# One core of a rational-and-bilinear transformer tail: half of the W3 tiles turned by VectorE instead of TensorE

### Which function is being tuned?

```python
attn = clustered_attention(q, k, v, centroids)          # x: 1536 tokens x 512
h = x @ w_in                                            # 512 x 2048
P = a[0] + a[1]*h + a[2]*h*h + a[3]*h*h*h
Q = 1.0 + abs(b[0])*abs(h) + abs(b[1])*h*h
x = (P / (Q + 1e-06)) @ w_out                           # 2048 x 512
a = x @ w1                                              # w1, w2: 512 x 1024
b = x @ w2
h = a * b @ w3                                          # w3: 1024 x 1024
out = h @ w_out2                                        # 1024 x 512, called w4 in the kernel
```

### What was edited?

W3 has 16 halves, n = 0 to 15. Halves 2 to 9 (tiles 1 to 4) are no longer transposed by TensorE. Their tiles are loaded by DMA in an order of 32 x 32 blocks, each quarter of the partitions getting another quarter of the columns, and VectorE's transpose, which turns each 32 x 32 block in place, then completes the transposition into a new SBUF tile W3T. Halves 0, 1 and 10 to 15 are transposed by TensorE as before. Since the transposed rows now stand in another order on the partitions, W4 is loaded in the same order (4 transfers instead of 1), and so are the columns of the plain W3 tiles (4 transfers a tile, in runs of 128 bytes). VectorE turns two halves in the last rational steps, four just after the rests of halves 0 and 1, and two in folding steps 3 and 4. The rests of the first pair of w1 and w2 blocks (1024, 512 and 256 elements a partition) go from GpSimd to VectorE, in steps 8, 9 and 14. The high part and the rest of a folded tile are made in odd steps, one step later in the program than before, and the activation sums are spread over the steps by another table.

```diff
@@ -139,6 +139,8 @@
         with ExitStack() as phase:
 
             W4RAW = ph("W4RAW", [P, 2, NF2, DM], F32)
+            ph("GAP_W3", [P, 4, FF2], F32)
+            W3T = ph("W3T", [P, 2, NF2, DM], F32)
         with ExitStack() as phase:
 
             AB = ph("AB", [P, NF2, T], F32)
@@ -253,6 +255,7 @@
         y_sum = sem("y_sum")
         y_sum_hi = sem("y_sum_hi")
         y_sum_lo = sem("y_sum_lo")
+        w3_turned = sem("w3_turned")
         ft_ready = sem("ft_ready")
         ft_hi = sem("ft_hi")
         ft_free = sem("ft_free")
@@ -464,7 +467,7 @@
                     nc.scalar.copy(x_chunk(0, m, c)[:, parted(c, m)], psum[:, 4 + m, parted(c, m)]).then_inc(y_hi, 1)
 
             def split_w4_hi(i):
-                act.wait_ge(ld_w4, 16)
+                act.wait_ge(ld_w4, 64)
                 if i % 4 == 0:
                     act.wait_ge(out_done, 2 * NF + 3 + i // 4)
                 nc.scalar.copy(W4[:, 1, i, :], W4RAW[:, 0, i, :]).then_inc(w4_hi, 1)
@@ -540,6 +543,8 @@
                 if n < LAST - 1:
                     cubic_end(dve, n)
                 quotient(dve, n - 1)
+                if LAST - 3 <= n < LAST - 1:
+                    turn_w3(dve, n - LAST + 5)
             cubic_end(dve, LAST - 1)
             newton_first(dve, LAST - 1)
             newton_second(dve, LAST - 1)
@@ -547,6 +552,8 @@
             g_rest_last(dve)
             for n in range(2):
                 w3_rest(dve, n)
+            for n in range(4, 8):
+                turn_w3(dve, n)
             y_rest(NCH - 1)
 
 
@@ -609,13 +616,29 @@
 
 
         FOLDS = 2 * NF2
+        TURNED = range(2, 10)
+
         def later_loads(sp):
 
             sp.wait_ge(out_done, 2 * NF + 2)
-            sp.dma_start(W4RAW[:, 0], w4.rearrange("(j p) m -> p j m", p=P)).then_inc(ld_w4, 16)
+            for g in range(4):
+                sp.dma_start(W4RAW[g * QUAD:(g + 1) * QUAD, 0],
+                             w4[g * 2 * P:(g + 1) * 2 * P].rearrange("(j c) m -> c j m", c=QUAD)).then_inc(ld_w4, 16)
+
+            def load_plain(i):
+                for g in range(4):
+                    sp.dma_start(W3R[:, i % 4, :].rearrange("p (j x c) -> p j x c", x=4, c=QUAD)[:, :, g, :],
+                                 w3[i * P:(i + 1) * P, g * 2 * P:(g + 1) * 2 * P].rearrange("p (j c) -> p j c", c=QUAD)).then_inc(ld_w3[i % 4], 16)
+
+            def load_blocks(i):
+                for g in range(4):
+                    sp.dma_start(W3R[g * QUAD:(g + 1) * QUAD, i % 4, :].rearrange("p (x n) -> p x n", x=4),
+                                 w3[i * P:(i + 1) * P, g * 2 * P:(g + 1) * 2 * P].rearrange("(x r) n -> r x n", x=4)).then_inc(ld_w3[i % 4], 16)
+
             sp.wait_ge(out_done, 2 * NF + 6)
-            for i in range(4):
-                sp.dma_start(W3R[:, i, :], w3[i * P:(i + 1) * P, :]).then_inc(ld_w3[i], 16)
+            for i in range(1, 4):
+                load_blocks(i)
+            load_plain(0)
             def load_pair(f):
 
                 if f >= 2:
@@ -627,8 +650,12 @@
                                  src[:, f * P:(f + 1) * P].rearrange("(k p) n -> p k n", p=P)).then_inc(ld_w12[f % 2], 16)
 
             for i in range(4, 8):
-                sp.wait_ge(ft_ready, 2 * (i - 4) + 2)
-                sp.dma_start(W3R[:, i % 4, :], w3[i * P:(i + 1) * P, :]).then_inc(ld_w3[i % 4], 16)
+                if i == 4:
+                    sp.wait_ge(ft_ready, 2)
+                    load_blocks(i)
+                else:
+                    sp.wait_ge(w3_turned, 2 * (i - 4))
+                    load_plain(i)
                 if i == 4:
                     load_pair(0)
                     load_pair(1)
@@ -701,7 +728,7 @@
 
             return RAWF[:, f % 2].rearrange("p (x j) n -> p x j n", j=2)
 
-        SUMS_STEP = (0, 0, 2, 3, 1, 2, 1, 1, 1, 3, 1, 3, 2, 3, 1, 4)
+        SUMS_STEP = (0, 0, 2, 1, 2, 0, 2, 1, 0, 1, 3, 2, 4, 3, 2, 5)
 
         def sums_of(n):
 
@@ -760,7 +787,7 @@
         def transpose_w3(pe, n):
             i, half = n // 2, n % 2
             if half == 0:
-                pe.wait_ge(ld_w3[i % 4], 16 * (i // 4 + 1))
+                pe.wait_ge(ld_w3[i % 4], 64 * (i // 4 + 1))
             if n < 2:
                 pe.wait_ge(g_ready, LAST - 3 + n)
             else:
@@ -770,19 +797,34 @@
                                            W3R[:, i % 4, (half * 4 + j) * P:(half * 4 + j + 1) * P], IDENT)
             last.then_inc(ft_ready, 1)
 
+        def w3_part(n):
+
+            return W3T[:, (n - 2) // 4, 4 + (n - 2) % 4, :] if n in TURNED else psum[:, n % 2, :]
+
+        def turn_w3(dve, n):
+
+            i, half = n // 2, n % 2
+            dve.wait_ge(ld_w3[i % 4], 64 * (i // 4 + 1))
+            dve.wait_ge(out_done, 2 * NF + (8 if n < 6 else 10))
+            nc.vector.transpose(w3_part(n).rearrange("p (j x r) -> p j x r", j=4, x=4),
+                                W3R[:, i % 4, :].rearrange("p (x j c) -> p j x c", x=4, j=8)[:, 4 * half:4 * half + 4]).then_inc(w3_turned, 1)
+
         def round_w3(act, n):
 
-            act.wait_ge(ft_ready, n + 1)
+            if n in TURNED:
+                act.wait_ge(w3_turned, n - 1)
+            else:
+                act.wait_ge(ft_ready, n + 1 if n < 2 else n - 7)
             if n >= 2:
                 act.wait_ge(fold_done, n - 1)
-            nc.scalar.copy(WT[:, n % 2, 0, :], psum[:, n % 2, :]).then_inc(ft_hi, 1)
+            nc.scalar.copy(WT[:, n % 2, 0, :], w3_part(n)).then_inc(ft_hi, 1)
 
         def w3_rest(dve, n):
 
             dve.wait_ge(ft_hi, n + 1)
             if n == 1:
                 dve.wait_ge(g_lo, LAST - 3)
-            nc.vector.tensor_tensor(WT[:, n % 2, 1, :], psum[:, n % 2, :], WT[:, n % 2, 0, :].bitcast(F32),
+            nc.vector.tensor_tensor(WT[:, n % 2, 1, :], w3_part(n), WT[:, n % 2, 0, :].bitcast(F32),
                                     ALU.subtract).then_inc(ft_free, 1)
 
         def bilinear_products(pe, mm):
@@ -802,7 +844,7 @@
 
             for n in range(FOLDS):
                 fold(n)
-                if n + 2 < FOLDS:
+                if TURNED.stop <= n + 2 < FOLDS:
                     transpose_w3(pe, n + 2)
             pe.wait_ge(acc_free, NCH * KT)
 
@@ -1002,8 +1044,8 @@
 
             for n in range(2, FOLDS):
                 round_w3(act, n)
-                if n % 2 == 0:
-                    fold_hi(n // 2 - 1)
+                if n % 2 == 1:
+                    fold_hi((n - 3) // 2)
                 if n == 6:
                     pair_hi(0)
                 if n == 7:
@@ -1224,12 +1266,26 @@
 
             for n in range(2, FOLDS):
                 w3_rest(dve, n)
-                if n % 2 == 0:
-                    fold_rest(dve, n // 2 - 1)
+                if n % 2 == 1:
+                    fold_rest(dve, (n - 3) // 2)
+                if n in (3, 4):
+                    turn_w3(dve, n + 5)
                 if n == 5:
                     pair_sums(0)
+                if n == 8:
+                    dve.wait_ge(w12_hi, 1)
+                    nc.vector.tensor_tensor(SW[:, 0, 1, A11:A22 + 1], pair_blocks(0), SW[:, 0, 0, A11:A22 + 1].bitcast(F32),
+                                            ALU.subtract).then_inc(w12_lo, 1)
+                if n == 9:
+                    dve.wait_ge(w12_hi, 2)
+                    nc.vector.tensor_tensor(SW[:, 0, 1, S1:S2 + 1], SX, SW[:, 0, 0, S1:S2 + 1].bitcast(F32),
+                                            ALU.subtract).then_inc(w12_lo, 1)
                 if n == 10:
                     pair_last(0)
+                if n == 14:
+                    dve.wait_ge(w12_hi, 3)
+                    nc.vector.tensor_tensor(SW[:, 0, 1, S4], RAWF[:, 0, 0:2, :], SW[:, 0, 0, S4].bitcast(F32),
+                                            ALU.subtract).then_inc(w12_lo, 1)
                 sum_rests(n - 2)
                 for at in sums_of(n):
                     sum_step(at)
@@ -1312,9 +1368,6 @@
                 pool.wait_ge(mid_added, 2 * n + 1)
                 nc.gpsimd.tensor_tensor(MID[:, 1, :], MID[:, 1, :], MID[:, 2, :], ALU.add).then_inc(mid_added, 1)
 
-            pair_lo(0)
-            sums_lo(0)
-            last_lo(0)
             for f in range(NF2):
                 add_middle(f, 0)
                 if f + 1 < NF2:
```

### What did one profiled run look like?

One profiled execution on the slowest core, in us unless ns is written; L12 is line 12 of the kernel. 1 busy time (PEld: TensorE's weight loads), 2 busy tenths in 40 slices (PEclk: granted clock), 3 DMA queues, 4 the chain that ended last, 5 costly groups with the idle time before them and its releaser, 6 DMA issues.

```text
span 735.4 us, 13339 instructions
## 1 busy us (share of the span) xinstructions
PE 725.8 (99%) x5091; PEld 605.8 (82%) x5091; DVE 536.0 (73%) x863; ACT 433.3 (59%) x770; POOL 357.2 (49%) x266
## 2 busy tenths in 40 slices
PE   8899999999999999999999999999999999999998
PEld 7667777777767788888888888887889999999898
DVE  7988888888855577678676786775876555577983
ACT  4367767666646888877766677773443333234542
POOL 5168787887875647742222223440204466553032
PEclk9999999999999999999999999999999999999999
DMA  8335545546321452000000031103111011000111
GB/s 164 85 85 130 143 121 147 150 115 155 101 56 36 118 163 69 1 1 0 1 1 0 1 112 65 53 19 96 58 30 29 29 30 29 29 1 15 44 58 58
DMA packets 67023, 47.79 MB, mean 65 GB/s; under 512 B 30544, under 2 KB 59408, under 8 KB 66960
## 3 DMA queue, kind: packets, MB, share of 16 engines
q1 hardware_dynamic: 66176, 46.75, 23.3%
q10 hardware_dynamic: 784, 0.20, 0.1%
HBM read 28.35 MB, written 3.15 MB: 43 GB/s over the span
## 4 chain that ended last, share of the span: by engine, by line
PE 92%; DVE 3%; SPq 2%; ACT 1%; issue 1%; DMA 1%; POOL 0%; DVEq 0%; ACTq 0%
PE psum L1449 90%; DVE psum L1984 1%; PE psum L1454 1%; PE psum L769 1%; DVE MROW L1984 1%; SPq L1388 1%; DVE OPS L1919 1%; DMA BQS<-NMT 1%; SPq L1371 0%; DVE psum L1952 0%; SPq L1348 0%; ACT P L1761 0%; PE psum L1527 0%; POOL G L573 0%; DVE psum L1959 0%
## 5 line engine op out<-in xcount | busy, mean ns | idle before, releaser
L573 POOL TENSOR_TENSOR G<-TT,G 128x512 fp32r<-128x512 f32 x47 | 61.1, 1301 | 150.0 <-ACT G L452 150.0
L2149 POOL TENSOR_TENSOR PSUMS<-PSUMS,P 128x768 f32<-128x768 f32 x64 | 108.3, 1692 | 17.2 <-ACT P L1761 9.1
L1761 ACT ACTIVATE P<-psum 128x768 f32<-128x768 f32 x96 | 76.3, 809 | 45.8 <-PE psum L1449 45.3
L1984 DVE TENSOR_REDUCE psum<-psum 128x1 f32<-128x768 f32 x90 | 86.4, 960 | 19.0 <-PE psum L1449 18.0
L1449 PE MATMUL psum<-G,WSPLIT 128*128 128x512 f32 x360 | 86.8, 390 | 0.3 <-POOL G L573 0.3
L1449 PE MATMUL psum<-XT,WSPLIT 128*128 128x512 f32 x360 | 86.5, 389 | 0.0
L500 DVE SCALAR_TENSOR_TENSOR HH<-UU,ABSB,psum 128x512 f32<-128x512 f32 x48 | 35.9, 747 | 69.0 <-ACT TT L430 68.9
L1449 PEld LDWEIGHTS psum<-G,WSPLIT 128*128 128x128 f32 x360 | 67.4, 188 | 15.2 <-POOL G L573 0.9
L1449 PEld LDWEIGHTS psum<-XT,WSPLIT 128*128 128x128 f32 x360 | 67.6, 188 | 14.0
L1449 PE MATMUL psum<-P,V 128*32 128x194 f32 x1536 | 76.0, 332 | 0.1
L1449 PE MATMUL psum<-XT,SW 128*128 128x384 f32 x384 | 71.7, 334 | 0.0
(11 more groups left out here) (169 smaller groups left out, 1496.0 us busy)
## 6 DMA issues: line engine op xcount, KB each, us to landing
W3R<-in_moe_w SPq DMA_DIRECT2D x8, 512.0 KB, 3.7
RAWF<-in_moe_w SPq DMA_DIRECT2D x16, 256.0 KB, 3.1
RAWQK<-in_q SPq DMA_DIRECT2D x16, 192.0 KB, 3.2
BQS<-OPS SPq DMA_DIRECT2D x16, 192.0 KB, 3.2
OPS<-OPS SPq DMA_DIRECT2D x16, 192.0 KB, 4.0
V<-in_v SPq DMA_DIRECT2D x16, 192.0 KB, 2.6
XT<-XH SPq DMA_DIRECT2D x64, 48.0 KB, 2.3
XT<-XL SPq DMA_DIRECT2D x64, 48.0 KB, 2.0
```

Source lines behind the costliest of these rows:

```text
L573: nc.gpsimd.tensor_tensor(G[:, n % 2, 1, :], TT[:, n % 4, :], G[:, n % 2, 0, :].bitcast(F32), ALU.subtract).then_inc(g_lo, 1)
L1761: nc.scalar.activation(P32[:, (2 * u + n) % 4, :, 0:QS].rearrange("p (x y) n -> p x y n", x=2), score_banks(u, n).rearrange("p x (y n) -> ...
L1984: nc.vector.tensor_reduce(rows[:, n:n + 1], maxima_banks(u, n), AX.XY, ALU.max).then_inc(sm_free, 1)
L2149: nc.gpsimd.tensor_tensor(total, P32[:, (2 * u) % 4, :, 0:QS] if n == 1 else total, P32[:, (2 * u + n) % 4, :, 0:QS], ALU.add).then_inc(p_ ...
```

### How fast was the old version?

| | |
|---|---|
| time, median of 3 runs | 738.47 us (738.21 to 739.19) |
| the profiled execution's own time | 737.22 us |
| its span in the trace | 735.4 us |
| granted TensorE clock | 1.00 |
| TensorE matmuls busy | 725.8 us (99%) |
| VectorE busy | 536.0 us (73%) |
| ScalarE busy | 433.3 us (59%) |
| GpSimd busy | 357.2 us (49%) |
| the folds | about 503.2 to 554.0 us of the span |

### Did it help?

Change in run time: -0.65%.

The changed kernel took 733.97 us (median of 6 runs, 732.59 to 734.62) against 738.53 us before (738.21 to 739.19). The ratio is 0.9935, 95% interval 0.9922 to 0.9948: faster by 0.65%, 4.8 us by the ratio (3.8 to 5.8). The forecast of 735.3 us had the direction, but the time lies 0.2 us under the low end of its range, and the gain is nearly half as large again as the 3.2 us of the forecast.

What follows compares the result with a forecast made beforehand. The prediction took TensorE to bound the kernel in the folds. From 738.5 us it took 3.5 us for transposes and added 0.3 us for folds held back by VectorE: 735.3 us, range 734.2 to 737.0 us.

Steps and rivals of the forecast that it cites:

- the sum of terms: Whole kernel: 738.5 us less 3.5 us of transposes plus 0.3 us for folds held back gives 735.3 us.
- TensorE's relief: In the folds: transposes of eight halves leave TensorE, nothing is added to it, and 3.5 us should reach the end whole.
- 8 x 0.44 = 3.5 us for the transposes: In the folds: four transposes add 0.44 us to TensorE's chain, and eight halves lose theirs, 3.5 us.
- chain free of waits: In the folds before the change: the chain that ended last is TensorE alone, without a wait, into the products.
- The allowance of 0.3 us: In the folds: 0.3 us added to the time for folds where VectorE's queue holds a rest back.
- VectorE would keep up, with over 1 us to spare: In the folds: at a pitch of 2.77 us, over 1 us is left before TensorE would starve.
- rounding and rest of 1.3 us: In each fold: ScalarE's rounding and VectorE's rest together take about 1.3 us of the 2.77 us pitch.
- the lost waits on folded tiles: In the folds: VectorE loses waits on folded tiles copied in even steps; no size given.
- GpSimd falls quiet: In the folds: GpSimd, busy during stretched VectorE instructions before, falls quiet; no size given.
- The way to the other side: Tiles 5 to 7 or W4 late, or VectorE behind in steps 12 to 14: about 740.5 us; slower had chance 0.05.

### Why the forecast had the direction and not the size

**Main cause.** TensorE was the bound in the folds and still is, and the change takes eight groups of four transposes off it. With four transposes put back behind each of the eight folds and all else as changed, nine folds took 28.36 us instead of 24.49 us and the kernel 737.74 us instead of 733.97 us (0.9996 of the time before instead of 0.9935). So 3.87 of the 4.33 us that the folds became shorter are TensorE's transposes. The other 0.47 us (rounded) are small waits of the kernel before, which the new order of VectorE's work removes (folded tiles copied in odd steps, another table of sums, the first pair's rests on VectorE): with that order alone the folds took 50.29 us instead of 50.76 us. The order is worth far more as the condition of the gain: the turns in the order of before took 738.36 us (ratio to before 0.9999, interval 0.9990 to 1.0008), the new order without the turns 738.14 us (1.0003, 0.9991 to 1.0014), and only both together 733.97 us (0.9935).

**The step that failed: the sum of terms.** The direction and the mechanism, TensorE's relief, came true; the sizes didn't. The forecast took 8 x 0.44 = 3.5 us for the transposes and took 0.3 us off for folds that VectorE would hold back, 3.2 us in all. Three terms were mis-sized:

- A group of four transposes costs 0.48 us, not 0.44 us. The chain of waits puts 0.44 us to the transposes and 2.77 us to the twelve matmuls behind them, but twelve matmuls with no transposes ahead take 24.49 / 9 = 2.72 us. The pitch with transposes is 3.21 us, and it is the difference of pitches that is freed. With one transpose a fold put back the nine folds took 25.68 us: 0.15 us for one and 0.48 us for four, thus about 0.11 us each and 0.04 us once. This is 0.37 us over eight groups.
- The kernel before already lost 0.47 us to rests that came late, 0.21 of it at the last fold, where the weight load waited 0.34 us for the WT rest. The forecast called its chain free of waits, since the chain shows those folds as TensorE's own.
- The allowance of 0.3 us wasn't needed: TensorE waits for no WT rest after the change.

Together 0.37 + 0.47 + 0.3 = 1.1 us, and 3.2 + 1.1 = 4.3 us, what the folds became shorter. That alone gives 734.2 us, the low end of the range. The medians differ by 0.2 us more; no term accounts for that, and it is small against the spread of the changed kernel's runs (732.59 to 734.62 us).

**VectorE would keep up, with over 1 us to spare.** That came true: the WT rest of each of folds 2 to 8 ended about 1.1 us before its fold began. But the reason given, rounding and rest of 1.3 us within a fold of 2.7 us, is not sufficient. The forecast did name the lost waits on folded tiles, without a term for them, and they are what it turns on. The same turns in the order of before gained nothing: 738.36 us, with the folds at 50.79 us. The margin is set by what stands in VectorE's queue ahead of the rest. In the order of before a folded tile's rest, made in even steps, waited for the very fold whose end also releases the next rounding; VectorE idled until then and did its sums afterwards, and the next WT rest came 3.5 us after that fold's end. In odd steps it needs no fold beyond the one that the rounding ahead of it has waited for: VectorE's waits for folded tiles, 8.2 us in the folds before, are gone, and the sums fill that time. With only the folded tiles copied in even steps again, the changed kernel took 742.19 us and TensorE waited seven times for a WT rest, 0.4 to 1.6 us each. The other parts of the order matter too, the table of sums and the rests taken off GpSimd; what the table alone is worth was not measured.

**GpSimd falls quiet: named, and put at nothing.** The forecast mentioned it without a term. With only the first pair's rests back on GpSimd the kernel took 737.30 us, 3.8 us above the changed kernel by the ratios to before (0.9987 and 0.9935). While GpSimd made those rests, the rest of a sum took 2.75 us instead of 0.55 us and a sum 1.51 us instead of 0.56 us, both with their inputs in SBUF and both ahead of a WT rest in VectorE's queue, which so came late. Moving the rests off GpSimd was a condition of the gain. The turns add a second exposure, which that kernel didn't meet: once a half is turned into SBUF, its WT rest reads two SBUF tiles, and with the turns in the order of before one such rest was stretched from 0.69 us to 2.09 us while GpSimd subtracted 1024 elements. In the kernel before the rest read PSUM and WT, and it ran in 0.69 us under the same GpSimd instruction (523.85 to 526.28 us):

```profile
524.70 0.69 DVE L785 TENSOR_TENSOR WT<-psum,WT 128x512 fp32r<-128x512 f32 x1 [0.69 <-ACT WT L778]
525.31 1.38 DVE L1080 TENSOR_TENSOR TX<-YS,TX 128x384 fp32r<-128x384 f32 x1
```

The instruction behind it, with both inputs in SBUF, was stretched, to 1.38 us from 0.55 us. The Trainium skill, page "SBUF — State Buffer", section "Who interferes with whom", says that a VectorE instruction with two SBUF inputs contends with a GpSimd instruction that reads SBUF, and that one with at most one SBUF input outside the two-port modes does not; the trace agrees, 2.09 us against 0.69 us. So moving a tile from PSUM to SBUF made its reader one that GpSimd can hold up.

**The way to the other side** named late DMAs and VectorE falling behind, at 740.5 us. The new loads brought the packets from 67,023 to 84,863, and nothing waited for W3 or W4. VectorE falling behind was a real danger, which the odd steps avert: with folded tiles copied in even steps the changed kernel took 742.19 us.

### What carries over to other kernels?

When work is moved off the engine that bounds a stage, price it by the difference of the pitches with and without it, and not by the share that the chain of waits gives it. Then look at the in-order queue that feeds that engine: put work that waits for the latest result one step later, behind work that can run, or the waits can take back all that the shorter pitch gives, as they did here (738.36 us with the turns in the old order). A tile that moves from PSUM to SBUF changes who its readers collide with.

### What did the runs show of the hardware?

The granted clock fell behind a single wait. In the changed kernel with the first pair's rests on GpSimd, TensorE was busy for 0.04 us in a stretch of 1.85 us; in the 2.35 us behind it the granted clock was 0.68 on average and in the next 4.87 us 0.80, means of stretches that hold both levels (1.2 and 2.4 GHz), and it was back at 1.00 behind them. This gave 7.22 us for two folds that otherwise take 5.44 us, so the clock's share of the loss in this one trace, 1.8 us, was nearly as large as the wait's, 2.0 us. In the changed kernel with folded tiles copied in even steps, waits of 1.4 and 1.6 us left the clock at 1.00. The Trainium skill, page "TensorE: Matmul & The Clock Gate", Part 1, describes the clock as gated by recent activity, with these two levels; the trace agrees in kind.

VectorE's transpose of 32 x 32 blocks took 0.69 us for 512 elements a partition from SBUF to SBUF, the same as a subtraction of that size (0.69 us), although it reads runs of 32 elements.
